# Taking the early block of expert 0 from 20 tiles instead of 24, and asking for it five iterations sooner

## The edit

The early block is made from the rows that expert 0 has in tiles 0 to 19 (group 4 is the last that counts) instead of tiles 0 to 23. The count is taken after group 4 is placed; GpSimd waits for the scatters of the first 20 tiles and asks for the early rows at iteration 28 instead of 33; and the scatter that waits for the loaded rows is that of tile 20 instead of tile 24. Where TensorE transposes and multiplies the early rows is not changed.

```diff
-    EARLY_GROUP = 5
+    EARLY_GROUP = 4
     EARLY_TILES = GROUPS[EARLY_GROUP][1]
...
-                if it == EARLY_TILES + 9:
+                if it == EARLY_TILES + 8:
                     for i in range(SCATTERS):
                         pool.wait_ge(scattered[i], 16 * (EARLY_TILES // SCATTERS))
                     pool.dma_start(x_in[:, 0:EARLY_ROWS // P, :], rows_dram[0:EARLY_ROWS, :].rearrange("(t p) d -> p t d", p=P)).then_inc(rows_loaded, 16)
```

## The program it belongs to

```python
# attention in chunks of 64 tokens: softmax(q k^T / sqrt(64)) v  -> x [4608, 512]
e_idx = np.argmax(x @ w_gate, axis=1)              # the expert of each token
for e in range(8):
    mask = e_idx == e
    h = np.maximum(x[mask] @ w1[e], 0.0)           # 512 -> 1024
    out[mask] = gate_w[mask, None] * eom[mask, e, None] * (h @ w2[e])
h = out @ w_in                                     # 512 -> 2048
g = np.where(h > 0.0, h, np.exp(np.minimum(h, 0.0)) - 1.0)
result = g @ w_out                                 # 2048 -> 512
```

## Baseline

| | |
|---|---|
| median of 3 runs | 1393.04 us (1392.76 to 1394.02) |
| profiled execution | 1390.43 us |
| its span | 1389.0 us |
| TensorE busy | 1352.9 us (97%) |
| VectorE busy | 584.4 us (42%) |
| ScalarE busy | 446.4 us (32%) |
| GpSimd busy | 163.1 us (12%) |
| share of TensorE in the chain that ended last | 95% |

### One profiled run, no edit

The page is one execution under the profiler, slowest core; times in us unless marked ns, Lnnn a source line. Parts: engine busy times, 40 slices in busy tenths (PEclk is TensorE's granted clock), DMA queues, the critical chain, the costliest instruction groups (busy, mean ns, idle before and its releaser), DMA issues.

```text
span 1389.0 us, 25584 instructions
## 1 busy us (share of the span) xinstructions
PE 1352.9 (97%) x9544; PEld 1205.8 (87%) x9545; DVE 584.4 (42%) x1113; ACT 446.4 (32%) x818; POOL 163.1 (12%) x264
## 2 busy tenths in 40 slices
PE   6999899999999999999999999999999999999996
PEld 5999899999999999988888888888888888888885
DVE  4777656254435343443423324333243333433332
ACT  2677444243334232332212213122132221222221
POOL 1444300000000000065100101001010010100101
PEclk9999899999999999999999999999999999999998
DMA  8898657154436333320200101001010010100000
GB/s 276 276 330 295 224 205 235 55 192 143 163 119 214 121 122 112 129 69 1 62 1 0 60 0 60 0 0 60 0 60 0 0 60 0 60 0 0 30 0 30
DMA packets 45621, 130.75 MB, mean 94 GB/s; under 512 B 6672, under 2 KB 14352, under 8 KB 45584
## 3 DMA queue, kind: packets, MB, share of 16 engines
q1 hardware_dynamic: 17760, 60.86, 12.9%
q0 software_dynamic: 14720, 48.28, 10.0%
q10 hardware_dynamic: 13104, 21.16, 4.5%
HBM read 91.69 MB, written 38.32 MB: 94 GB/s over the span
## 4 chain that ended last, share of the span: by engine, by line
PE 95%; issue 1%; DVE 1%; ACT 1%; DMA 1%; ACTq 0%; POOL 0%; SPq 0%; DVEq 0%; POOLq 0%
PE psum L1202 29%; PE psum L1204 28%; PE psum L1203 28%; PE psum L1136 2%; PE psum L1106 1%; PE psum L1087 1%; PE psum L1212 1%; PE psum L1098 1%; PE psum L1120 1%; ACT wa_hi L498 0%; DMA stage<-in_w_stream 0%; DMA qk<-in_qk_t 0%; PE psum L1149 0%; POOL out L486 0%; DVE wa_lo L741 0%
## 5 line engine op out<-in xcount | busy, mean ns | idle before, releaser
L704 ACT ACTIVATE elu<-psum 128x512 f32<-128x512 f32 x144 | 86.1, 598 | 551.5 <-PE psum L1204 551.5
L987 DVE TENSOR_SCALAR elu<-elu 128x512 f32<-128x512 f32 x144 | 62.1, 431 | 468.8 <-ACT elu L704 468.8
L1202 PE MATMUL psum<-wa_hi,h_hi 128*128 128x512 f32 x576 | 225.1, 391 | 0.0
L1203 PE MATMUL psum<-wa_lo,h_hi 128*128 128x512 f32 x576 | 224.2, 389 | 0.0
L1204 PE MATMUL psum<-wa_hi,h_lo 128*128 128x512 f32 x576 | 224.2, 389 | 0.0
L1203 PE MATMUL psum<-xs_lo,wb_hi 128*128 128x512 f32 x576 | 224.1, 389 | 0.0
L1204 PE MATMUL psum<-xs_hi,wb_lo 128*128 128x512 f32 x576 | 224.1, 389 | 0.0
L1202 PE MATMUL psum<-xs_hi,wb_hi 128*128 128x512 f32 x576 | 224.1, 389 | 0.0
L1202 PE MATMUL psum<-h_hi,wa_hi 128*128 128x272 f32 (+2 forms) x480 | 150.2, 313 | 5.2 <-ACT ranks L514 2.9
L1202 PE MATMUL psum<-xs_hi,wa_hi 128*128 128x272 f32 (+2 forms) x480 | 149.2, 311 | 0.4 <-DVE xs_lo L840 0.4
L1204 PE MATMUL psum<-xs_hi,wa_lo 128*128 128x272 f32 (+2 forms) x480 | 148.8, 310 | 0.0
(11 more groups left out here) (186 smaller groups left out, 1881.2 us busy)
## 6 DMA issues: line engine op xcount, KB each, us to landing
stage<-in_w_stream SPq DMA_DIRECT2D x80, 512.0 KB, 3.5
qk<-in_qk_t SPq DMA_DIRECT2D x36, 512.0 KB, 5.9
x_in<-rows_dram POOLq DMA_DIRECT2D x15, 768.0 KB, 5.9
y_dram<-y_out ACTq DMA_DIRECT2D x14, 768.0 KB, 5.6
v_in<-in_v ACTq DMA_DIRECT2D x36, 260.0 KB, 5.3
x_in<-y_dram POOLq DMA_DIRECT2D x8, 1024.0 KB, 5.6
rows_dram<-zeros POOLq DMA_DIRECT2D x8, 768.0 KB, 5.0
rows_dram<-zeros POOLq DMA_DIRECT2D x1, 1536.0 KB, 10.3
```

The costliest lines, as they stand in the source:

```text
L704: act.activation(elu_e[f % 2], mid[f % 4][:, :], ACT.Exp).then_inc(e_made, 1)
L987: dve.tensor_scalar(elu_e[f % 2], elu_e[f % 2], 1.0, -1.0, ALU.min, ALU.add).then_inc(t_made, 1)
L1202: pe.matmul(dst, a[0], b[0], start=first, stop=False)
L1203: pe.matmul(dst, a[0], b[1], start=False, stop=False)
```

## Forecast, written ahead of the run

TensorE was taken to set the pace in attention and routing, with the DMA engines full. 1393.0 us plus a 5.3 us stop and 0.5 us for the clock gave 1398.8 us, range 1395.0 to 1403.0.

## Measured

Change in run time: +0.98%.

| | before | after |
|---|---|---|
| median of 5 runs | 1393.04 us (1391.25 to 1394.02) | 1405.08 us (1402.29 to 1413.34) |
| ratio of the times | | 1.0098, 95% interval 1.0083 to 1.0113 |
| profiled execution (span) | 1390.43 us (1389.0) | 1404.64 us (1403.2) |

The kernel became 12.0 us slower. The block widths of the expert stage did not change: in both traces the products of one line have 224 calls at 272 columns, 96 at 328 and 160 at 384. So the expert stage did the same matrix work, and the difference has to be looked for in waits and in the clock.

The account below looks back on a forecast made before the run.

Parts of the forecast that it names:

- the early request removes no wait of TensorE: At the early block: the rows already arrive before TensorE wants them, so asking earlier removes no TensorE wait.
- the choice of group 6 would come late: On GpSimd in routing: both waits precede this choice, so its one-hot comes at about 125.2 us instead of 118.9.
- TensorE would stop at exactly that table: In routing: in-order TensorE stands still for group 6's one-hot from 120.2 to about 125.5 us.
- the expert stage would do the same work: Early block stays 272 columns wide, work unchanged if expert 0 has enough rows in 20 tiles; otherwise some 4 us more.
- the stop: TensorE waiting for group 6's one-hot: 5.3 us, with almost none of it given back later.
- the clock: TensorE behind its stop: 0.5 us added for a clock that may fall.
- The landing of the load: GpSimd's wait for the early rows: 7 us rather than 5.9, since the load meets full DMA engines.
- scatter of tile 19 to request: GpSimd's wait for its scatters to land: 7.3 us, from 105.28 to a request at about 112.6.
- the four scatters with the choice: GpSimd after the rows land: tiles 20 to 23 in four 1.3 us slots, then group 6's one-hot at about 125.2.

## Afterwards

### Why the direction was right and the size wrong

**The cause.** The changed kernel puts GpSimd's two waits, for its scatters and for the loaded rows, ahead of the choice of group 6, and TensorE, in order, stands 8.6 us for the table which that choice writes; then it works at half clock. From the scatter of tile 19, the last before the waits, to the first rows of the next block the trace takes 73.97 us instead of 62.02. With the same waits but the choice made first, the kernel took 1393.1 us (ratio 1.0012, 0.9999 to 1.0024) instead of 1405.1. With the count from 20 tiles and the request in its old place it took 1392.3 us, as before the change.

**What held.** The prediction said that the early request removes no wait of TensorE, that the choice of group 6 would come late, that TensorE would stop at exactly that table, and that the expert stage would do the same work. All four are in the trace. Of the first it left one thing out: before the change the rows landed at about 130.2 us (asked for at 125.04, landed 5.2 us later) and TensorE began to transpose them at 130.31 without waiting, so they came just in time and not well ahead. That an earlier landing brings nothing was then measured: with the choice made first the rows were there 10 us before TensorE took them, and the kernel was no faster. The prediction named 1398.8 us, with a range of 1395.0 to 1403.0; the measured 1405.1 lies above it. Two terms of the sum were too small: the stop, put at 5.3 us, was 8.7, and the clock, put at 0.5 us, was 3.3. Together they measured 12.0 us where the sum had 5.8.

**The landing of the load, the first mis-sized term.** The prediction took 7 us from the request to the scatter behind it, from 5.9 us measured where the engines were less busy. It was 124.80 - 114.17 = 10.6 us. The other steps nearly held: scatter of tile 19 to request 7.6 us against 7.3, and the four scatters with the choice 5.1 us against 5.6. So the stop grew from the forecast 5.3 us by 3.6 + 0.3 - 0.5 to the measured 8.7 (by the start of the ranking; the idle time of TensorE just before it is 8.6). The view of the DMA queues shows what the load shared the DMA engines with. Queues with packets, MB and share of 16 engines, and the issue of the load (KB, us to landing), after the change, from 113 to 126 us:

```profile
q1 hardware_dynamic: 696, 2.50, 47.9%
q10 hardware_dynamic: 571, 1.05, 21.4%
q0 software_dynamic: 209, 0.79, 15.5%
...
x_in<-rows_dram POOLq DMA_DIRECT2D x1, 768.0 KB, 9.9
```

The same in the kernel before, around its own request, from 124 to 131 us:

```profile
q0 software_dynamic: 209, 0.79, 31.4%
q10 hardware_dynamic: 24, 0.04, 1.3%
...
x_in<-rows_dram POOLq DMA_DIRECT2D x1, 768.0 KB, 5.2
```

The same 768 KB landed in 5.2 us with almost no other traffic and in 9.9 us beside 3.55 MB of attention inputs and weights, with the DMA engines at a share of 0.99 from 114 to 124 us. It is so in every trace: 9.1 to 10.0 us in the five where the rows are asked for early, 5.0 to 5.2 us in the three where they are asked for at the old place. No run took the other traffic away at the early place, so that the traffic is the reason is argued from the two places and not isolated. This fits what the Trainium skill says in "DMA: Bandwidth & Descriptors", section "Issuing engines are not separate DMA queues": transfers started by different engines run on the same 16 DMA engines and interleave; in the lines above the three queues share one stretch. The full engines stood in the rows of before; what was missing is the step from "full" to "nearly double the landing".

**The clock, the second mis-sized term.** The prediction allowed 0.5 us for it. After the stop TensorE was busy 9.85 of the 10 us from 130 to 140 us, at a granted clock of 0.50, that is 1.2 GHz, and the low clock lasted until 141 us. From the ranking of group 6 to the next block's rows it took 50.4 us against 47.1 before: 3.3 us net, 4.3 lost at first and 1.0 given back. The part given back fits a stretch of low clock that the kernel before has of its own a little later (0.65 from 150 to 155 us, behind the first product of the second layer at 148.4), where the changed one had 0.95 (165 to 170 us, behind 162.7). With 140 small products filling the wait the clock stayed at 1.00, the same stretch took 46.6 and 46.4 us in two traces, and on one chip the kernel took 1401.1 us against 1407.7 without them. The Trainium skill, in "TensorE: Matmul & The Clock Gate", section "What's actually happening", gives these two levels and says that the gate sets them by how busy the array has been; the trace agrees, 1.00 before the stop and 0.50 after it. How long the low level lasts behind such a stop, 11 us here with TensorE busy, is read from the rows. What remains with the products in the wait is the stop by itself: 7.1 and 7.6 us in the traces (69.1 and 69.6 us from the scatter of tile 19 to the next block's rows, against 62.0), 8.6 us (1401.1 - 1392.5) and 9.9 us (1401.8 - 1391.9) in the medians.

**The ledger.** 8.7 us of stop and 3.3 us of clock make 12.0 us, which a second trace of the changed kernel bears out with 11.6. That the medians differ by just 12.0 us as well is in part luck: on another chip they differed by 15.1 (1407.7 against 1392.5). In the profiled pair the spans differ by 14.2 us: 1.3 us more were lost before the change acts, a part that differs between traces of one kernel too, and 1.0 us in small pieces behind; neither was followed further.

**What did not happen.** Before the run in which only the choice was moved, I had expected a second gate to keep most of the loss, since tile 32 overwrites the buffer of tile 20 and that scatter goes out 11 us later than before. VectorE waited only 1.9 us for it: the scatter landed in at most 2.9 us, at a DMA share of 0.49 from 125 to 130 us, against 0.97 in the five before. The two waits are also not alike. The wait for the scatters alone, 4.6 us at iteration 28, left the kernel at 1393.2 us (ratio 1.0006). GpSimd's idle time took up most of it and its lead of 1.3 us over TensorE the rest. With that lead used up, the load's landing behind it could not be absorbed.

### What to carry to other kernels

An in-order engine that has slack on average may have none behind one particular instruction: before moving a blocking wait on it, list what it must deliver next and by when (here one small table, 1.3 us ahead of its reader), and keep that ahead of the wait. Take a transfer's landing time from a stretch as loaded as the one it moves to, and when TensorE stops for long, price the half-clock stretch behind the stop as well as the stop (here 3.3 us beside 8.7). Asking earlier for data for which nobody waits has nothing to give.

### What the runs showed of the hardware

- After a stop of 8.6 us TensorE worked at 0.50 clock from 130 to 141 us, though it was busy 9.85 us of the first 10; in the kernel with the choice made first, which stopped for 1.6 us, the mean was 0.80 in the 5 us window of the stop, 0.86 in the next and 1.00 from 135 us.
- 140 bf16 products of 128 columns with results that nobody reads took 7.98 us and kept the clock at 1.00 through the wait.
- The same 768 KB load took 5.2 us to land in one place of the kernel and 9.9 us in another, where it was asked for 11 us earlier (114.17 against 125.04); over all eight traces 5.0 to 5.2 us and 9.1 to 10.0 us.
